# Linear attention: query transposes regrouped, numerators moved ahead of the key-values

## The edit

The third set of query transposes of a group moves from the end of its own `attention` call to the next call, behind the first two sets of pair transposes and the first set of query transposes. The first numerators move from between the pair transposes to behind the first two projections, ahead of the key-values. The second set of pairs is transposed into bank 6 (that of the key-values) and the first set of queries into bank 7 (that of the numerators). The semaphores of the queries become one for each unit. The first query features get a second buffer for odd groups. VectorE shifts the first unit before it normalizes the first numerators; ScalarE makes the second key features before it moves the third set of pairs. An integer scratch tile in the routing is dropped for an existing one (not shown).

```diff
@@ -166,10 +166,10 @@
         rb = alloc(region, "rb", [P, TS, E])
         hot = alloc(region, "hot", [P, TS, E])
         pos = alloc(region, "pos", [P, TS], I32)
-        pos_hi = alloc(region, "pos_hi", [P, TS], I32)
         pos_lo = alloc(region, "pos_lo", [P, TS], I32)
         hi_b = alloc(region, "hi_b", [P, TS], BF16)
         lo_b = alloc(region, "lo_b", [P, TS], BF16)
+        qT_other = alloc(region, "qT_other", [P, PER_UNIT, 2, P])
         region.close()
 
 
@@ -256,13 +256,21 @@
         gate_at = spare[:, TS * P:TS * P + TS * 3 * T_MAX].rearrange("p (a t s) -> p a t s", s=TS, a=3)
         tok_at = qT[:].rearrange("p s c t -> p (s c t)").bitcast(BF16)[:, 0:TS * 2 * T_MAX].rearrange("p (a t s) -> p a t s", s=TS, a=2)
 
+        def query_place(par, u):
+
+            return qT_other[:] if par and u == 0 else qT[:, PER_UNIT * u:PER_UNIT * (u + 1), :, :]
+
+        def query_bank(g, u):
+
+            return ps_pairs[0] if u == 0 and isinstance(g, int) and g == GROUPS - 1 else ps_queries[u]
+
         def rows_of(t):
 
             return (second_hi, second_lo) if isinstance(t, int) and t == 1 else (xt_hi, xt_lo)
 
         bank = ctx.enter_context(nc.psum_tensor("bank", [P, 8, BANK], F32))
 
-        ps_pairs, ps_queries, ps_proj, ps_kv, ps_num = (0, 1, 1), (0, 0, 1), ((2, 3), (4, 5)), 6, 7
+        ps_pairs, ps_queries, ps_proj, ps_kv, ps_num = (0, 6, 1), (7, 0, 1), ((2, 3), (4, 5)), 6, 7
 
         ps_last, ps_rank, ps_perm = 2, 4, 7
 
@@ -296,10 +304,10 @@
         v_zero = sem("v_zero")
         xT_done, xT_moved = sem("xT_done"), sem("xT_moved")
         proj_done, max_done, shift_done = sem("proj_done"), sem("max_done"), sem("shift_done")
-        exp_k_done, exp_q_done = sem("exp_k_done"), sem("exp_q_done")
+        exp_k_done, exp_q_done = sem("exp_k_done"), [sem(f"exp_q_done{u}") for u in range(UNITS)]
         z_halved, z_added, z_mixed, z_summed = sem("z_halved"), sem("z_added"), sem("z_mixed"), sem("z_summed")
         kvT_done, kvT_moved, kv_done, kv_moved = sem("kvT_done"), sem("kvT_moved"), sem("kv_done"), sem("kv_moved")
-        qT_done = sem("qT_done")
+        qT_done = [sem(f"qT_done{u}") for u in range(UNITS)]
         num_done, den_done, rden_done, x_done = sem("num_done"), sem("den_done"), sem("rden_done"), sem("x_done")
         part_done, lg_zero, lg_added, lg_summed = sem("part_done"), sem("lg_zero"), sem("lg_added"), sem("lg_summed")
         route_step, exp_in, route_exp = sem("route_step"), sem("exp_in"), sem("route_exp")
@@ -764,19 +772,20 @@
 
             def transpose_queries(g, par, u):
                 for j in range(PER_UNIT):
-                    last = tr(bank[:, ps_queries[u], j * P:(j + 1) * P],
+                    last = tr(bank[:, query_bank(g, u), j * P:(j + 1) * P],
                               shifted[par][:, Q_MIX + PER_UNIT * u + j, :], ident[:])
-                last.then_inc(qT_done, 1)
-
-            def numerators(g, b, to=ps_num):
+                last.then_inc(qT_done[u], 1)
+
+            def numerators(g, par, b, to=ps_num):
 
                 if b == 0:
-                    pe.wait_ge(exp_q_done, UNITS * g + 2)
+                    pe.wait_ge(exp_q_done[0], g + 1)
+                    pe.wait_ge(exp_q_done[1], g + 1)
                     pe.wait_ge(kv_moved, g + 1)
                     if not (isinstance(g, int) and g == 0):
                         pe.wait_ge(x_done, 2 * g)
                 else:
-                    pe.wait_ge(exp_q_done, UNITS * (g + 1))
+                    pe.wait_ge(exp_q_done[2], g + 1)
                     if to == ps_num:
                         pe.wait_ge(x_done, 2 * g + 1)
                 own = [(1 + QS * b + j, j) for j in range(QS)]
@@ -784,7 +793,7 @@
                     for c in range(2):
                         for m in range(2):
                             last = mm(bank[64 * m:64 * (m + 1), to, at * DX:at * DX + DEN + 1],
-                                      qT[:, s, c, 64 * m:64 * (m + 1)], kv[:, c, b if s else m, 0:DEN + 1],
+                                      query_place(par, s // PER_UNIT)[:, s % PER_UNIT, c, 64 * m:64 * (m + 1)], kv[:, c, b if s else m, 0:DEN + 1],
                                       start=(c == 0), stop=(c == 1))
                 last.then_inc(num_done, 1)
 
@@ -795,48 +804,55 @@
                 if nxt:
                     pe.wait_ge(qk_loaded[npar], 8 * 16 * (n // 2 + 1))
                     if not (isinstance(g, int) and g <= 0):
-                        pe.wait_ge(exp_q_done, UNITS * g - 1)
+                        pe.wait_ge(exp_q_done[1], g)
                     transpose_pairs(n, npar, 0)
+                    if not (isinstance(g, int) and g <= 0):
+                        pe.wait_ge(kv_moved, g)
+                    transpose_pairs(n, npar, 1)
+                if cur and nxt:
+                    pe.wait_ge(shift_done, UNITS * g + 2)
+                    if not (isinstance(g, int) and g < 2):
+                        pe.wait_ge(x_done, 2 * g - 2)
+                    transpose_queries(g, par, 0)
                 if prev:
-                    numerators(g - 1, 0)
-                if nxt:
-                    if not (isinstance(g, int) and g <= 0):
-                        pe.wait_ge(exp_q_done, UNITS * g)
-                    transpose_pairs(n, npar, 1)
-                if cur:
-                    pe.wait_ge(shift_done, UNITS * g + 2)
-                    if nxt:
-                        pe.wait_ge(xT_moved, UNITS * n + 1)
-                    else:
-                        pe.wait_ge(exp_q_done, UNITS * g - 1)
-                    transpose_queries(g, par, 0)
+                    pe.wait_ge(shift_done, UNITS * g)
+                    pe.wait_ge(xT_moved, UNITS * (g + 1))
+                    transpose_queries(g - 1, npar, 2)
                 if nxt:
                     project(n, npar, 0)
                     project(n, npar, 1)
+                if prev:
+                    if nxt:
+                        pe.wait_ge(exp_q_done[0], g + 1)
+                    numerators(g - 1, npar, 0)
+                if cur and not nxt:
+                    pe.wait_ge(exp_q_done[1], g)
+                    transpose_queries(g, par, 0)
                 if cur:
                     key_values(g, par)
                     if nxt:
                         key_sums(g)
                 if prev:
-                    numerators(g - 1, 1)
+                    numerators(g - 1, npar, 1)
                 if not nxt:
                     key_sums(g)
                 if nxt:
-                    pe.wait_ge(xT_moved, UNITS * n + 2)
+                    if not (isinstance(g, int) and g <= 0):
+                        pe.wait_ge(exp_q_done[2], g)
                     transpose_pairs(n, npar, 2)
                 if cur:
                     pe.wait_ge(shift_done, UNITS * (g + 1))
-                    pe.wait_ge(exp_q_done, UNITS * g + 1)
+                    if nxt:
+                        pe.wait_ge(xT_moved, UNITS * n + 1)
+                    else:
+                        pe.wait_ge(exp_q_done[0], g + 1)
                     transpose_queries(g, par, 1)
                     key_values_by_feature(g)
+                    if not nxt:
+                        pe.wait_ge(exp_q_done[2], g)
+                        transpose_queries(g, par, 2)
                 if nxt:
                     project(n, npar, 2)
-                if cur:
-                    if nxt:
-                        pe.wait_ge(xT_moved, UNITS * n + 3)
-                    else:
-                        pe.wait_ge(exp_q_done, UNITS * g)
-                    transpose_queries(g, par, 2)
 
             pe.wait_ge(const_ready, 1)
             for _ in range(WARM_FIRST):
@@ -849,8 +865,8 @@
                 attention(2 * i + 1, 1)
             attention(GROUPS - 2, 0)
             attention(GROUPS - 1, 1, nxt=False)
-            numerators(GROUPS - 1, 0)
-            numerators(GROUPS - 1, 1, ps_last)
+            numerators(GROUPS - 1, 1, 0)
+            numerators(GROUPS - 1, 1, 1, ps_last)
 
 
 
@@ -1100,34 +1116,38 @@
                 nc.scalar.activation(phi_k[npar][:, slots, 0, :], src, ACT.Exp)
                 nc.scalar.activation(phi_k[npar][:, slots, 1, :], src, ACT.Exp, scale=-1.0).then_inc(exp_k_done, 1)
 
-            def query_features(g, u):
-                act.wait_ge(qT_done, UNITS * g + u + 1)
-                src = bank[:, ps_queries[u], 0:PER_UNIT * P].rearrange("p (s t) -> p s t", t=P)
-                slots = slice(PER_UNIT * u, PER_UNIT * (u + 1))
-                nc.scalar.activation(qT[:, slots, 0, :], src, ACT.Exp)
-                nc.scalar.activation(qT[:, slots, 1, :], src, ACT.Exp, scale=-1.0).then_inc(exp_q_done, 1)
-
-            def attention(g, par, cur=True, nxt=True):
+            def query_features(g, par, u):
+                act.wait_ge(qT_done[u], g + 1)
+                src = bank[:, query_bank(g, u), 0:PER_UNIT * P].rearrange("p (s t) -> p s t", t=P)
+                to = query_place(par, u)
```

(35 more changed lines are left out.)

## The program it belongs to

```python
def _attn_ref(q, k, v, w_phi):            # (4, 8, 576, 64), w_phi (64, 128)
    def phi(x):
        proj = np.einsum('bhsd,df->bhsf', x, w_phi)
        proj = proj - np.max(np.abs(proj), axis=-1, keepdims=True)
        return np.concatenate([np.exp(proj), np.exp(-proj)], axis=-1)
    q_p, k_p = (phi(q), phi(k))
    kv = np.einsum('bhsf,bhsd->bhfd', k_p, v)
    z = np.sum(k_p, axis=2)
    num = np.einsum('bhsf,bhfd->bhsd', q_p, kv)
    den = np.einsum('bhsf,bhf->bhs', q_p, z)[..., None] + 1e-06
    return num / den

def reference(...):
    x = attention output, (2304, 512)
    x = _moe_ref(x, ...)    # top-1 of 8 experts, 512 -> 1024 -> 512, two gates
    return _moe2_ref(x, ...)  # 512 -> 2048 -> 512 with h * sigmoid(h)
```

## Baseline

| | before |
|---|---|
| time, median of 3 (lowest to highest) | 896.69 us (896.1 to 898.87) |
| profiled execution: its own time / its span | 898.41 us / 896.6 us |
| TensorE (PE) busy | 874.4 us, 98% of the span |
| VectorE (DVE) busy | 555.3 us, 62% |
| ScalarE (ACT) busy | 433.7 us, 48% |
| GpSimd (POOL) busy | 297.7 us, 33% |
| PE's share of the chain that ended last | 90% |
| numerators (L786), share of the chain | 4% |
| projections (L726), share of the chain | 3% |
| key-values (L740), share of the chain | 3% |
| query transposes (L767), share of the chain | 2% |

### Its profile

The page is one execution under the profiler, slowest core; times in us unless marked ns, Lnnn a source line. Parts: engine busy times, 40 slices in busy tenths (PEclk is TensorE's granted clock), DMA queues, the critical chain, the costliest instruction groups (busy, mean ns, idle before and its releaser), DMA issues.

```text
span 896.6 us, 19131 instructions
## 1 busy us (share of the span) xinstructions
PE 874.4 (98%) x6829; PEld 789.3 (88%) x6830; DVE 555.3 (62%) x823; ACT 433.7 (48%) x793; POOL 297.7 (33%) x264
## 2 busy tenths in 40 slices
PE   7999999979999999999999999999999999999997
PEld 5878888868888888888888899999999989999997
DVE  4767777768903699950280145642568798878882
ACT  4555555553344433344343566665666644343330
POOL 4677776643444445643453210000000011111111
PEclk9999999999999999999999999999999999999999
DMA  5455555414821677652120028645467545343421
GB/s 158 124 162 148 154 153 154 135 43 154 270 78 65 191 243 252 203 145 87 48 69 23 25 77 218 178 121 139 122 192 202 167 135 169 119 140 119 133 80 48
DMA packets 127445, 122.01 MB, mean 136 GB/s; under 512 B 35808, under 2 KB 102496, under 8 KB 127392
## 3 DMA queue, kind: packets, MB, share of 16 engines
q1 hardware_dynamic: 119680, 103.09, 39.4%
q0 software_dynamic: 3504, 11.28, 3.9%
q10 hardware_dynamic: 4208, 6.93, 2.1%
HBM read 86.39 MB, written 34.88 MB: 135 GB/s over the span
## 4 chain that ended last, share of the span: by engine, by line
PE 90%; SPq 4%; DVE 2%; DMA 1%; issue 1%; ACT 0%; POOLq 0%; POOL 0%; DVEq 0%; ACTq 0%
PE bank L712 23%; PE bank L714 23%; PE bank L713 23%; PE bank L786 4%; PE bank L726 3%; PE bank L740 3%; PE bank L923 2%; PE bank L707 2%; PE bank L767 2%; SPq L359 1%; PE bank L893 1%; PE bank L760 1%; PE bank L962 1%; SPq L361 1%; PE bank L868 1%
## 5 line engine op out<-in xcount | busy, mean ns | idle before, releaser
L695 POOL DMA_INDIRECT out<-temps,ids x18 | 25.1, 1396 | 326.2 <-DVE temps L1570 323.7
L712 PE MATMUL bank<-ops,place 128*128 128x384 f32 (+1 forms) x357 | 119.5, 335 | 2.3 <-DVE place L1669 2.1
L714 PE MATMUL bank<-ops,place 128*128 128x384 f32 (+1 forms) x357 | 118.3, 331 | 0.0
L713 PE MATMUL bank<-ops,place 128*128 128x384 f32 (+1 forms) x357 | 118.3, 331 | 0.0
L667 POOL TENSOR_TENSOR h_lo<-h_raw,h_hi 128x512 fp32r<-128x512 f32 x49 | 76.5, 1580 | 125.5 <-ACT h_hi L1176 125.5
L1632 DVE TENSOR_TENSOR temps<-temps,bank 128x384 f32<-128x384 f32 x72 | 39.8, 554 | 74.8 <-PE bank L714 74.5
L712 PE MATMUL bank<-place,ops 128*128 128x256 f32 x294 | 83.2, 283 | 0.0
L713 PE MATMUL bank<-place,ops 128*128 128x256 f32 x294 | 83.2, 283 | 0.0
L714 PE MATMUL bank<-place,ops 128*128 128x256 f32 x294 | 83.2, 283 | 0.0
L1541 DVE CAST w_hi<-ahead 128x1024 fp32r<-128x1024 f32 x48 | 53.4, 1113 | 45.8 <-PE bank L714 45.7
L712 PE MATMUL bank<-w_hi,h_hi 128*128 x200 | 80.4, 402 | 0.2 <-issue 0.2
(11 more groups left out here) (240 smaller groups left out, 2161.5 us busy)
## 6 DMA issues: line engine op xcount, KB each, us to landing
ahead<-in_moe_w SPq DMA_DIRECT2D x56, 512.0 KB, 4.4
h_rows<-temps SPq DMA_DIRECT2D x96, 192.0 KB, 2.4
w_raw<-h_rows SPq DMA_DIRECT2D x17, 512.0 KB, 4.1
y_sorted<-y ACTq DMA_DIRECT2D x25, 256.5 KB, 3.1
raw<-h_rows SPq DMA_DIRECT2D x10, 512.0 KB, 3.7
tail<-h_rows SPq DMA_DIRECT2D x9, 512.0 KB, 3.7
qk<-in_k SPq DMA_DIRECT2D x32, 128.0 KB, 2.8
vs<-in_v SPq DMA_DIRECT2D x32, 128.0 KB, 2.3
```

The costliest lines, as they stand in the source:

```text
L695: nc.gpsimd.indirect_dma_start(out=out[:, :], out_offset=bass.IndirectOffsetOnAxis(ap=ids[:, t:t + 1], axis=0), in_=o_sb[2 * (s % 2) + i], ...
L712: mm(o, left_hi, right_hi, start=first, stop=False, skip_group_check=shared)
L713: mm(o, left_hi, right_lo, start=False, stop=False, skip_group_check=shared)
L714: return mm(o, left_lo, right_hi, start=False, stop=last, skip_group_check=shared)
```

## Measured

The edit hardly moved the run time (-0.36%).

| | before | after |
|---|---|---|
| time, median of 11 runs each | 898.42 us | 895.0 us |
| ratio of times, 95% interval | | 0.9964 (0.9948 to 0.998) |
| profiled execution: its own time / its span | 898.41 / 896.6 us | 895.0 / 893.0 us |
| PE busy | 874.4 us, 98% | 869.5 us, 97% |
| first expert matmul starts | 213.36 us | 210.26 us |

The change makes the kernel 0.36% faster, about 3.2 us. That is some twice the 1.6 us that was forecast. The predicted time, 895.1 us, lies by the measured one only by luck: the median before rose from 896.69 us (3 runs) to 898.42 us (11 runs).

The account below looks back on a forecast made before the run. The prediction took TensorE to bound attention, so only its own time or new waits count. From 896.69 us it took 2.1 us for fewer transpose entries and added 0.5 us for waits: 895.1 us, range 892.8 to 897.3 us.

Parts of the forecast that it names:

- TensorE is the bound there: In the attention groups, TensorE is busy all 20.00 us between 100 and 120 us; VectorE, ScalarE and GpSimd stay below 14.1.
- One entry into a run of transposes fewer: Per attention group, three runs of transposes become two, saving one 0.15 us entry; 2.1 us over about 14 full groups.
- One wait becomes tight: Second projection waits for the previous group's third VectorE shift: 0.17 us slack, costing up to about 0.05 us a group.
- Sum: Whole kernel: 896.69 us before, minus 2.1 us for transpose entries, plus 0.5 us for waits, gives 895.1 us.
- The likeliest case given: Whole kernel's time stays within 0.3% of the kernel before; chance 0.56.
- The strongest way to the other side: Third shift comes later, TensorE waits 0.3 us in each of 14 groups; about 899 us, no chance of its own given.

## Review

### Why the prediction was right in its mechanism and too small in its size

The main cause of the measured gain is that TensorE changes the shape of its array seven times in a group before and five times after. In a group TensorE works in three shapes: 128x128 (transposes, key-values by feature), 64x128 (projections) and 128x64 (numerators, key-values, key sums). Each of the changes saved was worth about 0.15 us. Before, the 40 first numerators stood between transposes, and the key-values stood behind projections. After, numerators and key-values run one behind the other in one shape, and the transposes around the numerators have joined. Two changes fewer are 0.30 us; a new wait takes 0.08 us back; the time of one group, its period, fell by 0.22 us, from 11.12 to 10.90 us, and 13 or 14 of them are 2.9 to 3.1 us of the measured 3.2 us. The predicted 895.1 us beside the measured 895.0 us is luck: the gain was forecast as 1.6 us from a time before of 896.69 us, which came out as 898.42 us over more runs.

The Trainium skill ("TensorEngine Tiling (Array Packing)", Key Properties) says that changing the tiling mode, and not just the tile, drains TensorE. These runs agree that such a change costs time, about 0.15 us: with one 2-column matmul in the 128x128 shape between two stages in the 128x64 shape a group took 11.36 us, with two in the neighbours' own shape 11.02 us.

- **TensorE is the bound there, and only its own time or a new wait counts.** Right. With the first numerators put back between the transposes, together with the bank of the first query set and VectorE's order, and the rest of the change kept, the time was that of the kernel before (898.51 beside 898.6 us), and so was the period, 11.12 us.
- **One entry into a run of transposes fewer, 0.15 us a group, 2.1 us in all.** This is the step that failed. The price was right; the count was one where it is two. The prediction read the 0.48 us of a first set of three transposes beside the 0.33 us of a second as a thing of transposes. It came with a change of shape in front of other matmuls too: the 16 key-value matmuls took 1.88 us behind the projections and take 1.73 us behind the numerators. The profile of before had the sign of it: the four key-value matmuls behind those 16 took 0.43 us, and four times that is 1.73 us, not 1.88 us. The term is 0.30 us a group, some 4.2 us in all.
- **One wait becomes tight and may cost 0.05 us a group.** The wait is for VectorE's shift of the third unit, whose banks the second projection of the next group reuses. Right in the place and too small in the size, which rested on no row. In the changed kernel the shift ends at 103.97 us. The 24 projections start at 103.36 us, so the second half is due half of 1.54 us later, at 104.13 us. Although the shift is done 0.16 us ahead of that, the group of 24 takes 0.08 us longer; with the shift made 0.4 us shorter the 0.08 us was gone and the period 10.82 us (895.23 us in all, no clear gain, as loads of q then held TensorE up at some groups). The term is 14 x 0.08 = 1.1 us, not 0.5 us.
- **Sum.** 4.2 - 1.1 = 3.1 us instead of 2.1 - 0.5 = 1.6 us. Both terms were half of what they are or less, with opposite signs, so their errors partly cancelled. The likeliest case given, within 0.3%, was missed narrowly: 0.36%, with an interval of 0.2 to 0.52%.
- **The strongest way to the other side, a wait of 0.3 us that eats the gain,** did not come with the change, but lies near. With the third query transposes and their features put back ahead of the next group's pairs, ScalarE began to move the pairs 0.76 us later (2.21 us in place of 1.45 us behind the start of the third projection), TensorE waited 0.43 us for them in eleven groups of the trace, and the kernel was slower than before by 0.23% (0.04 to 0.42%). That part of the change saves nothing itself; it keeps the wait away.

### What to carry to other kernels

Write down the array shape of every stage of TensorE in its program order and count the changes; where two stages in one shape can stand side by side, each change saved was worth 0.15 us here, and a busy share of 100% does not show it, only the starts do. Check then which waits the moved work used to cover: the numerators covered the move of the pairs, and without moving the third query transposes too the kernel came out slower than before. A wait that ended 0.16 us ahead of its matmul was not free.

### What the runs showed of the hardware that was not expected

- A semaphore that was there 0.16 us before the next matmul was due still cost TensorE 0.08 us a group. The weight loads are held up with the matmuls: those of the 24 projections take 1.50 us, and 1.42 us with the shorter shift. Why they are is not shown.
- With TensorE's period at 10.82 us the loads of q and k began to end the wait at some groups (0.16 to 0.19 us of idle time, three times), which they did not do there at 11.12 us. Attention then took no less than at 10.90 us (153.48 and 153.31 us for the same stretch). The next gain on TensorE in this loop would need earlier loads; that was not tried.
